# Four small changes at once in a fused attention and two-MLP kernel: first loads, last weight blocks, one pair of exponentials, one subtraction

**Profiler page.** The page is one execution under the profiler, slowest core; times in us unless marked ns, Lnnn a source line. Parts: engine busy times, 40 slices in busy tenths (PEclk is TensorE's granted clock), DMA queues, the critical chain, the costliest instruction groups (busy, mean ns, idle before and its releaser), DMA issues.

```text
span 876.5 us, 17073 instructions
## 1 busy us (share of the span) xinstructions
PE 860.5 (98%) x6344; PEld 721.3 (82%) x6344; DVE 629.6 (72%) x1214; ACT 566.7 (65%) x1040; POOL 343.6 (39%) x497
## 2 busy tenths in 40 slices
PE   7999999999999999999999999999999999999998
PEld 4666766666677989889899999999999999999996
DVE  6999999999936451633556678758768768858866
ACT  3788998888866342533464666667667666666664
POOL 4666888667526311201111332333323322332332
PEclk9899999999999999999999999999999999999999
DMA  6813441343001000000032300000000000000000
GB/s 166 221 37 84 109 94 45 83 110 125 3 1 53 21 1 1 2 1 1 1 97 70 148 1 13 24 1 1 37 1 1 37 1 1 36 0 0 36 0 36
DMA packets 30394, 37.17 MB, mean 42 GB/s; under 512 B 4720, under 2 KB 18544, under 8 KB 30320
## 3 DMA queue, kind: packets, MB, share of 16 engines
q1 hardware_dynamic: 29920, 35.90, 14.9%
q10 hardware_dynamic: 400, 0.30, 0.1%
HBM read 31.46 MB, written 4.72 MB: 41 GB/s over the span
## 4 chain that ended last, share of the span: by engine, by line
PE 59%; issue 23%; POOL 11%; DVE 5%; ACT 1%; POOLq 0%; DVEq 0%; ACTq 0%
PE h_ps L1034 12%; PE y_ps L1171 12%; POOL w_lo L528 9%; PE s_ps L1066 8%; PE m_ps L1147 8%; PE f_ps L1236 7%; PE o_ps L1107 7%; DVE ntop L838 3%; PE t_ps L1082 3%; DVE kept L848 1%; PE s_ps L1061 1%; PE lt_ps L1183 1%; ACT expd L581 1%; POOL thresh L458 1%; POOL w_lo L442 1%
## 5 line engine op out<-in xcount | busy, mean ns | idle before, releaser
L1147 PE MATMUL m_ps<-y_hi,w 128*128 128x384 f32 x768 | 211.8, 337 | 0.0
L528 POOL TENSOR_TENSOR w_lo<-w_rest,w_hi 128x512 fp32r<-128x512 f32 x84 | 109.5, 1303 | 253.9 <-ACT w_hi L701 253.7
L1147 PEld LDWEIGHTS m_ps<-y_hi,w 128*128 128x128 f32 x768 | 140.3, 188 | 3.9
L581 ACT ACTIVATE expd<-s_ps,ntop 128x576 f32<-128x576 f32 x144 | 105.5, 742 | 42.8 <-DVE ntop L838 41.9
L1147 PE MATMUL m_ps<-y_lo,w 128*128 128x384 f32 x384 | 129.0, 336 | 0.0
L701 ACT CAST w_hi<-w_rest 128x512 fp32r<-128x512 f32 x84 | 52.2, 622 | 109.0 <-PE f_ps L1236 105.6
L838 DVE TENSOR_REDUCE ntop<-s_ps 128x1 f32<-128x576 f32 x144 | 106.7, 757 | 14.7 <-PE s_ps L1066 8.5
L848 DVE SCALAR_TENSOR_TENSOR kept<-s_ps,thresh,expd 128x576 f32<-128x576 f32 x144 | 112.3, 815 | 3.8 <-POOL thresh L458 1.0
L1236 PE MATMUL f_ps<-w_hi,g_hi 128*128 128x512 f32 x288 | 113.4, 394 | 0.7 <-POOL w_lo L528 0.7
L1236 PE MATMUL f_ps<-w_hi,g_lo 128*128 128x512 f32 x288 | 113.8, 395 | 0.0
L960 DVE SCALAR_TENSOR_TENSOR g<-u,z 128x384 f32<-128x384 f32 x96 | 53.2, 554 | 83.0 <-ACT u L717 83.0
(11 more groups left out here) (88 smaller groups left out, 1682.4 us busy)
## 6 DMA issues: line engine op xcount, KB each, us to landing
q_sb<-q_t SPq DMA_DIRECT2D x28, 288.0 KB, 5.2
v_sb<-v_main SPq DMA_DIRECT2D x16, 256.0 KB, 3.1
stage<-w_in SPq DMA_DIRECT2D x16, 256.0 KB, 2.8
out<-o_sb SPq DMA_DIRECT2D x5, 768.0 KB, 3.6
w_rest<-w_out SPq DMA_DIRECT2D x7, 512.0 KB, 5.4
k_sb<-k_t SPq DMA_DIRECT2D x21, 144.0 KB, 4.8
stage<-w_in SPq DMA_DIRECT2D x4, 512.0 KB, 8.1
stage<-w_out SPq DMA_DIRECT2D x4, 512.0 KB, 6.2
```

The lines of the kernel that those rows point to most:

```text
L528: nc.gpsimd.tensor_tensor(w4[1][n % 2], w4_rows(n % F2, 1)[:, 0, :], f32(w4[0][n % 2]), ALU.subtract).then_inc(w4lo_made, 1)
L581: nc.scalar.activation(expd[:, tile % 2, :].rearrange("p (a b) -> p a b", a=2), s_ps[tile % 2][:, :, 0:HALF], ACT.Exp, bias=ntop[:, tile % ...
L1147: last = nc.tensor.matmul(m_ps[n % 4][:, 0:GC], w[n % F2][:, k, :], y[odd][:, k, :], start=(k == 0 and m == 0), stop=(k == C - 1 and m == 2))
```

**Timings so far.**

| | before |
|---|---|
| median of 3 executions | 877.96 us (877.4 to 879.78) |
| the profiled execution | 878.23 us, span 876.5 us |
| PE busy | 860.5 us, 98% |
| DVE busy | 629.6 us, 72% |
| ACT busy | 566.7 us, 65% |
| POOL busy | 343.6 us, 39% |
| chain that ended last | PE 59%, issue 23%, POOL 11%, DVE 5%, ACT 1% |

**Computes.**

```python
def _attn_ref(q, k, v, tau):
    scores = scale * np.matmul(q, k.transpose(0, 1, 3, 2))
    thresh = np.max(scores, axis=-1, keepdims=True) - tau
    scores = np.where(scores >= thresh, scores, -1000000000.0)
    attn = np.exp(scores - np.max(scores, axis=-1, keepdims=True))
    attn = attn / (np.sum(attn, axis=-1, keepdims=True) + 1e-09)
    return np.matmul(attn, v)

def _moe_ref(x, w_in, w_out, g_ln):          # 512 -> 1024 -> 512
    h = x @ w_in
    e = np.exp(h - np.max(h, axis=-1, keepdims=True))
    solu = h * e / (np.sum(e, axis=-1, keepdims=True) + 1e-09)
    mu, var = mean and variance of solu over the last axis
    return ((solu - mu) / np.sqrt(var + 1e-06) * g_ln) @ w_out

def _moe2_ref(x, w_in, w_out):               # 512 -> 2048 -> 512
    h = x @ w_in
    return (np.maximum(h, 0.0) + np.log1p(np.exp(-np.abs(h)))) @ w_out
```

**Patch.** First loads: the first keys and queries of pairs 0 and 1 are issued from SP and ACT in turn, the second copy of each query head is made by a VectorE copy where it was a DMA of its own, tau is issued from ACT, and TensorE starts its first idle transposes before the zeros are made, 12 of them where there were 16. The second images of the first keys are scaled at step 1 and not 2. Steps 3 to 5 get six more idle transposes each. Last blocks: w4 blocks 14 and 15 of the last group get buffers of their own and are split in steps 18 and 22 of the last pair of groups; before they were split in the two common buffers after the last exponentials. In the last attention step the second exponential comes behind the evictions of the transposes. The low part of x tile 0 is made by GpSimd in step 70, before it was VectorE after the last step.

```diff
@@ -55,6 +55,7 @@
 QCOLS = 2 * (SEQ + LEFT)
 STAGES = 4
 LAG = 3
+LAST_BLOCKS = (18, 22)
 EARLY = 4
 PREPARED = 12
 W4_LOADS = 4
@@ -163,7 +164,7 @@
 
         y_hi1 = sb("y_hi1", [P, C, GC], FP32R, where=phase)
         y_lo1 = sb("y_lo1", [P, C, GC], FP32R, where=phase)
-        sb("gap5", [P, STAGES * DFF1 - 2 * C * GC], where=phase)
+        w4_last = [sb(f"w4_last{n}", [P, DM], FP32R, where=phase) for n in range(2)]
 
         w3_items, w4_hi = [None] * F2, [None] * 2
 
@@ -195,8 +196,8 @@
         w4_rest = sb("w4_rest", [P, F2 - 2, DM], where=phase)
         for n in range(PREPARED, F2):
             w3_item(n)
-        sb("gap3", [P, 2 * F1 * GC + 2 * F1 * DM - GROUP * DM - (F2 - 2) * DM - (F2 - PREPARED) * 2 * C * P],
-           where=phase)
+        w4_last += [sb(f"w4_last{n}", [P, DM], FP32R, where=phase) for n in range(2, 4)]
+        sb("gap3", [P, 2 * F1 * GC + 2 * F1 * DM - GROUP * DM - F2 * DM - (F2 - PREPARED) * 2 * C * P], where=phase)
 
         g_lo = sb("g_lo", [P, GR, GC], FP32R, where=phase)
         w4_lo = sb("w4_lo", [P, 2, DM], FP32R, where=phase)
@@ -206,6 +207,7 @@
             w3_item(n)
         w3 = [[item[:, half, :, :] for item in w3_items] for half in range(2)]
         w4 = [[slot[:, :] for slot in w4_hi], [w4_lo[:, n, :] for n in range(2)]]
+        w4_last = [[slot[:, :] for slot in w4_last[part::2]] for part in range(2)]
         y_hi, y_lo = [y_hi0, y_hi1], [y_lo0, y_lo1]
         m_ps = [ps(f"m_ps{n}", [P, BANK], phase) for n in range(4)]
         f_ps = [ps(f"f_ps{n}", [P, DM], phase) for n in range(GROUP)]
@@ -219,7 +221,7 @@
         w4_in = [sem(f"w4_in{n}") for n in range(W4_LOADS)]
         ident_made, ones_made = sem("ident_made"), sem("ones_made")
         zero_made, eps_made = sem("zero_made"), sem("eps_made")
-        k_scaled = sem("k_scaled")
+        k_scaled, q_copied = sem("k_scaled"), sem("q_copied")
         q_head, q_rest, k_head = [[sem(f"{name}{n}") for n in range(2)] for name in ("q_head", "q_rest", "k_head")]
 
         s_made = sem("s_made")
@@ -251,6 +253,7 @@
         g1_made, g2_made = sem("g1_made"), sem("g2_made")
         ghi_made, glo_made = sem("ghi_made"), sem("glo_made")
         w4hi_made, w4lo_made = sem("w4hi_made"), sem("w4lo_made")
+        last_hi, last_lo = sem("last_hi"), sem("last_lo")
         f_made, f_out = sem("f_made"), sem("f_out")
         last_made = sem("last_made")
         last_dve, last_act = sem("last_dve"), sem("last_act")
@@ -323,6 +326,10 @@
 
             return w4_first[:, n:n + count, :] if n < 2 else w4_rest[:, n - 2:n - 2 + count, :]
 
+        def is_last(j):
+
+            return isinstance(j, int) and j >= F2 * MG - 2
+
         def parts(n):
 
             return n + min(n, C)
@@ -342,6 +349,11 @@
         def q_images(slot):
 
             return q_sb[:, slot, :].rearrange("p (h c) -> p h c", h=2)[:, :, 0:SEQ]
+
+        def first_keys(pair):
+
+            return [(k_sb[halves[a], pair, 0, lo:hi], k_d[pair, :, 0, at:at + hi - lo])
+                    for a, lo, hi, at in k_pieces(pair)]
 
         @block.sync
         def _(sp):
@@ -358,10 +370,10 @@
                 sp.dma_start(v_sb[halves[pair % 2], slot, KT, :, :], v_left_d[pair, :, :, :]).then_inc(v_in[slot], 16)
                 sp.dma_start(v_sb[:, slot, 0:KT, :, :], v_main_d[pair, :, :, :, :]).then_inc(v_in[slot], 16)
 
-            for pair in range(2):
-                for half in halves:
-                    sp.dma_start(q_sb[half, pair, 0:HEAD], q_d[pair, :, 0, 0:HEAD]).then_inc(q_head[pair], 16)
-            sp.dma_start(tau_sb[:, :], tau_d.partition_broadcast(P)).then_inc(tau_in, 16)
+            sp.dma_start(*first_keys(0)[1]).then_inc(k_head[0], 16)
+            sp.dma_start(q_sb[halves[0], 0, 0:HEAD], q_d[0, :, 0, 0:HEAD]).then_inc(q_head[0], 16)
+            sp.dma_start(*first_keys(1)[1]).then_inc(k_head[1], 16)
+            sp.dma_start(q_sb[halves[0], 1, 0:HEAD], q_d[1, :, 0, 0:HEAD]).then_inc(q_head[1], 16)
             for pair in range(2):
                 for half in halves:
                     sp.dma_start(q_sb[half, pair, HEAD:SEQ], q_d[pair, :, 0, HEAD:SEQ]).then_inc(q_rest[pair], 16)
@@ -477,6 +489,12 @@
                 if u < DOUBLES:
                     make_threshold(2 * u)
                     make_threshold(2 * u + 1)
+                if u == DOUBLES - 2:
+
+                    pool.wait_ge(xhi_made, 1)
+                    src = xt[:, 0:C * GC].rearrange("p (c n) -> p c n", c=C)[:, :, 0:P]
+                    nc.gpsimd.tensor_tensor(x_lo[:, 0, :, :], src, f32(x_hi[:, 0, :, :]),
+                                            ALU.subtract).then_inc(xlo_made, 1)
                 if u == DOUBLES - 1:
                     probabilities(GROUPS - 2, [2])
                 for group in complete(u - 1):
@@ -484,7 +502,7 @@
                         probabilities(group)
                 if u == DOUBLES - 2:
                     probabilities(GROUPS - 2, [0, 1])
-                if u == 2:
+                if u == 1:
                     for pair in range(2):
                         scale_first_keys(pair, 1)
                 unit, step = divmod(u, PT)
@@ -530,18 +548,25 @@
 
             for j in range(2 * F2):
                 w4_low(j, j)
-            with pool.Fori(1, MG // 2) as i:
+            with pool.Fori(1, MG // 2 - 1) as i:
                 for n in range(2 * F2):
                     w4_low(2 * F2 * i + n, n)
+            for n in range(2 * F2 - 2):
+                w4_low(F2 * (MG - 2) + n, n)
+                if n in LAST_BLOCKS:
+                    m = LAST_BLOCKS.index(n)
+                    pool.wait_ge(last_hi, m + 1)
+                    nc.gpsimd.tensor_tensor(w4_last[1][m], w4_rows(F2 - 2 + m, 1)[:, 0, :], f32(w4_last[0][m]),
+                                            ALU.subtract).then_inc(last_lo, 1)
 
 
         @block.scalar
         def _(act):
 
-            for pair in range(2):
-                for a, lo, hi, at in k_pieces(pair):
-                    act.dma_start(k_sb[halves[a], pair, 0, lo:hi], k_d[pair, :, 0, at:at + hi - lo]
-                                  ).then_inc(k_head[pair], 16)
+            act.dma_start(*first_keys(0)[0]).then_inc(k_head[0], 16)
+            act.dma_start(*first_keys(1)[2]).then_inc(k_head[1], 16)
+            act.dma_start(*first_keys(1)[0]).then_inc(k_head[1], 16)
+            act.dma_start(tau_sb[:, :], tau_d.partition_broadcast(P)).then_inc(tau_in, 16)
             nc.scalar.preload_act_table_set("natural_log_exp_and_others")
 
             def w_high(n):
@@ -613,6 +638,7 @@
                 old = 2 * v - LAG_T
                 if 2 * v < TILES:
                     exponential_of(2 * v)
+                if 2 * v < TILES and v != DOUBLES - 1:
                     exponential_of(2 * v + 1)
                 if 0 <= old < TILES:
                     transposed(old // 2, 0)
@@ -621,6 +647,8 @@
                     act.wait_ge(left_made, old // 2 + 1)
                     col = prob_col(old)
                     nc.scalar.copy(p_sb[:, KT, col:col + P], l_ps[:, 0:P]).then_inc(l_made, 1)
+                if v == DOUBLES - 1:
+                    exponential_of(2 * v + 1)
                 six = (v - LAG_T // 2 - LAG_V + 1) // 3
                 if v % 3 == 2 and 0 <= six < SIXES:
 
@@ -805,12 +833,12 @@
                     mlp2(i, n)
             for n in range(2 * F2 - 2):
                 mlp2(MG // 2 - 1, n)
-
-            last, n = F2 * (MG - 2), 2 * F2 - 2
-            soft(last + n, n)
-            soft(last + n + 1, n + 1)
-            w4_high(last + n, n)
-            w4_high(last + n + 1, n + 1)
+                if n in LAST_BLOCKS:
+
+                    m = LAST_BLOCKS.index(n)
+                    nc.scalar.copy(w4_last[0][m], w4_rows(F2 - 2 + m, 1)[:, 0, :]).then_inc(last_hi, 1)
+            for n in range(2 * F2 - 2, 2 * F2):
+                soft(F2 * (MG - 2) + n, n)
 
             act.wait_ge(stored, 16 * (MG - 1))
             act.wait_ge(last_made, 2)
@@ -823,7 +851,11 @@
             dve.wait_ge(eps_made, 1)
             for slot in range(4):
                 nc.vector.memset(v_sb[halves[1 - slot % 2], slot, KT, :, :], 0.0).then_inc(zero_made, 1)
-            dve.wait_ge(tau_in, 16)
+            for pair in range(2):
+
+                dve.wait_ge(q_head[pair], 16)
+                nc.vector.tensor_copy(q_sb[halves[1], pair, 0:HEAD], q_sb[halves[0], pair, 0:HEAD]
+                                      ).then_inc(q_copied, 1)
 
             def x_low(i, n):
                 slot = n % 2
@@ -883,8 +915,8 @@
                         raise_sums(group)
                     if group == GROUPS - 2:
                         invert(group)
-            for n in range(2):
-                x_low(0, n)
+            dve.wait_ge(xlo_made, 1)
+            x_low(0, 1)
 
             def transposed_low(i, m):
 
@@ -1022,7 +1054,6 @@
         @block.tensor
         def _(pe):
             pe.wait_ge(ident_made, 1)
-            pe.wait_ge(zero_made, 4)
 
```

(21 more changed lines are left out.)

**After the run.** The edit saved 0.52% of the run time.

The changed kernel takes 874.42 us (873.95 to 875.04, 6 executions). Beside it, the kernel before took 879.77 us (877.4 to 879.95, 6 executions). The ratio is 0.9948, with a 95% interval of 0.9935 to 0.9961, so the kernel is faster by some 0.5%. The kernel before gathers near 877.3 us or near 880 us, so the size of the difference in us depends on which of its executions are taken; the two profiled executions are 878.23 and 873.95 us, with spans of 876.5 and 872.2 us, 4.3 us apart.

A forecast was written before the change was run, and what follows sets the result against it. TensorE never idles in the MLPs and alternates with VectorE in attention (3.25 us a step), so only its losses at start, seam and end can be won: 0.8 + 1.2 + 0.7 + 0.9 = 3.6 us, giving 874.3 us (872.6 to 876.6).

The forecast's parts named there:

- The sum of four terms: Whole kernel: start 0.8, steps 3 to 6 1.2, seam 0.7 and end 0.9 us won, together 3.6 us.
- What TensorE wins in front of the MLPs reaches the end in full.: TensorE has no idle time in the MLPs, so each win at start or seam should reach the end in full.
- Start: First scores, at 5.65 us behind 16 transposes, come near 4.7 us, held by the copied queries; 0.8 us won.
- Steps 3 to 6 of attention: Late second-key scaling and a 0.50 clock lose 1.65 us; added transposes and earlier scaling give back 1.2 us.
- Seam: Before the first MLP, TensorE waits 1.18 us for an eviction behind two exponentials; moving one and x_lo gives 0.7 us.
- End: TensorE's 0.74 us wait for block 14's low part and VectorE's slowing by GpSimd's late subtractions go; 0.9 us won.
- The split in mid-group costs nothing.: Last pair of groups: splitting the last w4 blocks there falls in idle time of ScalarE and GpSimd.
- The strongest way to the other side: Late keys at step 1, scores pushed back while the clock falls, x_lo delaying probabilities: 4 us lost against 1.7 won, 880.5 us.

**Why the prediction was right.**

The measured 874.42 us lies 0.1 us beside the predicted 874.3 and in the range; the kernel was called faster, and it is. The main cause of the gain is that waits of TensorE in the first 31 us, at the seam (the passage from attention to the first MLP) and behind the last exponentials were removed, together with a fall of its granted clock to 0.50 between 20 and 27 us, and that TensorE, which has no idle time in the MLPs, carried each gain to the end. Between the profiles of before and after, 2.76 of 4.38 us are won by the scores of step 7 (1.17 of them are the price of the low clock), 0.40 at the seam and 1.29 at the end, and the MLPs between took 616.57 us in both. The sum of four terms, 0.8 + 1.2 + 0.7 + 0.9 = 3.6 us, had all of them in the right place, three too small and one too large.

The close hit has a share of luck. The terms were read from a profiled execution of 878.23 us, in which the clock fell, and taken off a median of 877.96 us; the profiled execution of the changed kernel took 873.95 us, 4.3 us less than that of the kernel before and not 3.6. And the kernel before runs at 877.3 us when its clock does not fall (mean granted clock 1.000, 21 of 51 executions) and near 880 us at a mean of 0.994 (17 of 51). The prediction did not see that the low clock, 1.17 of the 1.65 us that it found lost in steps 3 to 6, comes only in a part of the executions.

- **"What TensorE wins in front of the MLPs reaches the end in full."** Right, and it is the step that carries the rest. In all 14 profiles the stretch from the first product of the first MLP to the last `up` (the product with the third matrix) took 616.55 to 616.57 us.
- **Start, 0.8 us predicted.** The first scores were expected at 4.7 us, where they had been at 5.65, behind fewer and earlier transposes and a shorter line of DMA issues. The profile shows 1.20 us won by the scores of step 3; with both the old loads and the old transposes put back the kernel took 875.33 us against 874.06 beside it, 1.27 us more. The first scores came at 4.34 us, since the first keys and queries landed earlier than estimated. The split was not predicted: by the medians 0.46 us belong to the loads, with the transposes old, and 0.81 to the 12 early transposes, with the loads new. The two do not add: with the old loads and the early transposes the kernel took 876.16 us, no better than with both old. Why was not shown; its profile has TensorE slow until 10 us.
- **Steps 3 to 6 of attention, 1.2 us predicted.** 1.56 us came in the profiles. The prediction took both parts of the loss for real, a threshold that waits for the late key scaling (0.41 us) and the low clock (1.17 us), which was right. It also said that the added transposes and the earlier scaling should together give it back, and there the mechanism was only half seen. Without the transposes the stretch took 13.16 us instead of 13.09, within the 13.08 to 13.23 us of the kernels that had both, and without the earlier scaling 13.50; only without both did the granted clock fall to 0.50 and the stretch take 14.67 us. The transposes are an insurance, worth nothing measurable while the keys are scaled early. The Trainium skill, "TensorE: Matmul & The Clock Gate", section "What's actually happening", says that the array is throttled by default and that activity releases the throttle. The trace agrees in direction, with 0.50 only in the kernels with the longest gap before step 4 (1.7 us) and no transposes.
- **Seam, 0.7 us predicted, 0.40 came.** This is the term that was too large. TensorE waited for an eviction behind two exponentials, and one was to be taken away. The eviction did come earlier by 0.7 us (the wait fell from 1.18 to 0.49 us). But the postponed exponential of 0.78 us now stood before ScalarE's copy of x, for which the next product waits 0.23 us. With that exponential behind the copy too, the seam took 0.30 us less. The low part of x tile 0 (x_lo) on GpSimd was worth 0.13 us of the seam.
- **End, 0.9 us predicted, 1.29 came.** The prediction counted the wait of 0.74 us for the low part of w4 block 14 and some 0.2 us for VectorE operations slowed by GpSimd. With the last blocks put back alone the stretch behind `up` took 1.30 us more (0.91 up to the first product with block 14, 0.39 behind it) and the kernel 876.28 us. VectorE's sum of 0.56 us took 1.12 us beside GpSimd's subtraction, and the cast of 0.36 us took 1.34, so that TensorE waited 0.41 us for the operand of the last block. This second wait is what was counted with too little. The Trainium skill, "SBUF — State Buffer", section "Who interferes with whom", says that a VectorE instruction with two SBUF inputs and a GpSimd instruction that reads SBUF exclude each other and that the later one blocks. The trace agrees for the sum in the main: it starts at 865.77 us, during the first subtraction (865.20 to 866.61 us), and ends 0.28 us behind it. That is sooner than its full 0.56 us behind it, so it was not held up all the time.
- **The split in mid-group costs nothing.** Splitting blocks 14 and 15 during the last pair of groups was to fall in idle time of ScalarE and GpSimd. Right: the stretch that holds it is 616.57 us in both kernels.
- **The strongest way to the other side, 880.5 us.** It was made of late keys at step 1, scores pushed back by the transposes while the clock falls all the same, and x_lo delaying the last probabilities. None of it cost anything (and its own figures, 4 us lost against 1.7 won, give 880.3 us). GpSimd waited 0.81 us for the keys at step 1, but was ready for the next thresholds; the clock stayed at 1.00, and TensorE's idle time before the scores of steps 4 to 6 (0.48, 0.24 and 0.39 us) shows that the transposes did not hold them; and x_lo in step 70 took 1.28 us of GpSimd in which no threshold was due.

**What to carry to other kernels.**

Where one engine has no idle time in the long middle, list its waits in front of and behind that middle, and move what they wait for; gains of 0.4 to 1.6 us each then add up. When an operation is put off to let another pass, look at who waits for everything behind it in that queue, and put it behind the last of them. Where the executions of one kernel fall into groups, look at each one's mean granted clock before a term is read from one profile: a loss that this profile shows may be missing in the others. With effects of 0.1 to 0.5 us, compare the lengths of stretches between the same two instructions in the traces, since the total carries the chances of the first microseconds with it.

**What the runs showed of the hardware.**

- Two edits that both keep TensorE's clock up do not add: the six idle transposes a step and the earlier key scaling, undone alone, cost 0.07 us (within the spread of the kernels that had both, 13.08 to 13.23 us) and 0.41 us in steps 3 to 6, together 1.58 us. With neither, TensorE idled 1.7 us, and the granted clock stood at 0.50 (its lower level of 1.2 GHz) in the steps that followed; without the transposes alone the longest gap was 1.22 us, and it stayed at 1.00 (2.4 GHz).
- Such a fall comes in some executions and not in others. With both edits undone the mean granted clock was 0.994 to 0.997 in six of twelve executions and 0.999 or 1.000 in six. In the kernel before, 21 of 51 executions at 1.000 took 877.21 to 877.42 us, four at 0.996 took 878.41 to 878.46, 1.1 us more, which fits the 1.17 us that the fall cost in the profiles, and 17 at 0.994 took 879.67 to 880.32. So its two groups of times go with the granted clock. Where the clock fell in the slowest group is not known, since only one execution, at 0.996, was profiled. Nor is a fall excluded in every kernel with both edits: with the old first loads two of twelve executions had 0.998.
- With the same code the first scores took 0.76 us a tile in some executions and 1.33 us in others, and step 1 started between 7.84 and 9.16 us. The profile's granted clock reads 1.00 in the first 10 us of both, so that this is the clock is only argued, from the ratio of 1.75. The Trainium skill, "TensorE: Matmul & The Clock Gate", section "What's actually happening", says that the moment at which the clock first rises differs from run to run, which agrees with these rows. It puts the difference at 500 ns either way; here the slow rows end at 4.3 us in one profile and at 9.2 us in another, so the measured spread is far wider.
- What makes the first scores slow stays open. They took 1.33 us a tile behind an idle time of 0.61 us, but also right behind the transposes, and 1.06 and 0.76 us behind idle times of 0.45 and 0.44 us. A kernel with ten matmuls of ones in place of the transposes, started at 1.12 us and not at 1.42, did not settle it.
